# q transposed by VectorE blocks and DMA in place of TensorE, in a fused linear attention and two-MLP kernel

### Which function is being tuned?

```python
def _attn_ref(q, k, v):
    q_s = softmax(q, axis=-1)            # over the 64 elements of a head (eps 1e-9 in the sum)
    k_s = softmax(k, axis=2)             # over the 576 tokens
    kv = np.einsum('bhsd,bhse->bhde', k_s, v)
    return np.einsum('bhsd,bhde->bhse', q_s, kv)

def _moe_ref(x, w_in, w_out, alpha):
    h = x @ w_in
    g = np.maximum(h, 0.0) + alpha * np.minimum(h, 0.0)
    return g @ w_out

def _moe2_ref(x, w_in, w_out, g_ln):
    h = x @ w_in
    solu = h * softmax(h)
    ln = (solu - mean(solu)) / np.sqrt(var(solu) + 1e-06) * g_ln
    return ln @ w_out
```

### What was edited?

For batches 2 to 7 the main part of q is no longer transposed on TensorE. DVE turns the 32 by 32 blocks within each unit (`q_blocks`, units 1 and 2 at f = 12, units 3 and 4 at f = 13) from V into `stage`; SP stores each half (512 KB) to a DRAM scratch and, with both stores issued, reads it back into V's place in 16 DMAs (`turn_q`), which move the blocks to their partitions. ACT and DVE make qTh and qTl from there instead of from PSUM; ACT takes unit 1 at f = 14 instead of 13. The 64 remaining tokens stay on TensorE. The products X1 to X4 go into the banks m1 and m0 in turn, though the wait ahead of each for the copies of the one before it stays. The next k and v loads are issued after these DMAs, v after the last qTl. Batches 0 and 1 are as before (`first`, `by_pe`).

```diff
--- before.py
+++ after.py
@@ -47,6 +47,7 @@
     y_dram = nc.dram_tensor("y_scratch", (NC, KT, P, TOK), F32).ap()
     z_dram = nc.dram_tensor("z_scratch", (2, P, F2), F32).ap()
     xr_dram = nc.dram_tensor("xr_scratch", (P, KT, B, REM), F32).ap()
+    qz_dram = nc.dram_tensor("qz_scratch", (2, P, 2 * TOK), F32).ap()
     kx_dram = nc.dram_tensor("kx_scratch", (P, DM // 32), F32).ap()
 
     with ExitStack() as ctx:
...
@@ -265,10 +270,21 @@
                 return m0
             return ps_h[:, 1, :] if unit == 0 else ps_y[:, unit - 1, :]
 
-        def x_bank(unit, first):
+        def x_bank(unit, first, by_pe=False):
+            if by_pe:
+                return m1
             if not first:
-                return m1
+                return (m1, m0)[unit % 2]
             return ps_y[:, unit - 1, :]
+
+        qT = V[:, :, :, :].rearrange("p t h d -> p (t h d)")[:, 0:MAIN].rearrange("p (j n) -> p j n", j=KT)
+        qz = stage[:, :, :]
+
+        def by_block(buf):
+            return buf.rearrange("p (i t a) -> p t i a", i=4, t=TT)
+
+        def by_token(buf):
+            return buf.rearrange("p (t i a) -> p t i a", t=TT, i=4)
 
         def q_slot(j, first):
             if first and j >= 2:
...
@@ -344,6 +361,19 @@
                 sp.wait_ge(y_st, 64 * c)
                 sp.dma_start(kb4, kx_dram.rearrange("p n -> (p n)").unsqueeze(0).to_broadcast([P, TT * DM])
                              ).then_inc(kb_in, 16)
+
+            def turn_q(b):
+                for n in range(2):
+                    sp.wait_ge(qz_ok, 4 * (b - 2) + 2 * n + 2)
+                    sp.dma_start(qz_dram[n].rearrange("p (u c) -> p u c", u=2),
+                                 qz[:, 2 * n:2 * n + 2, :]).then_inc(qz_st[n], 16)
+                for n in range(2):
+                    sp.wait_ge(qz_st[n], 16 * (b - 1))
+                    for j in range(4):
+                        for u in range(2):
+                            sp.dma_start(qT[32 * j:32 * (j + 1), 2 * n + u, :].rearrange("b (i c) -> b i c", i=4),
+                                         qz_dram[n].rearrange("(i b) (u j c) -> u j b i c", i=4, u=2, j=4)[u, j]
+                                         ).then_inc(qz_in[n], 16)
 
             def store_xr(b):
                 sp.wait_ge(xr_ok, b + 1)
@@ -370,7 +400,7 @@
                 else:
                     sp.wait_ge(qn_ok, 3 * b)
                     load_heads(A, k, b, k_in)
-                    sp.wait_ge(qt_ps, 5 * b)
+                    sp.wait_ge(ql_ok, 4 * b)
                     load_v(b)
                     store_y(c - 1)
                     spread_kmax(c, b)
@@ -379,6 +409,8 @@
                 if first:
                     for u in range(22, 2 * NF):
                         load_w(u)
+                else:
+                    turn_q(b)
                 store_xr(b)
 
             chunk(0, first=True)
@@ -428,7 +460,7 @@
             w2i = w_in2.rearrange("(a p) n -> p a n", p=P)
             w2o = w_out2.rearrange("(a p) n -> p a n", p=P)
             half = NF2 // 2
-            sp.wait_ge(qt_ps, 5 * B)
+            sp.wait_ge(ql_ok, 4 * B)
             sp.dma_start(raw2[0].rearrange("p (a n) -> p a n", a=2), w2i[:, 0:2, :]).then_inc(w2v_in, 16)
             sp.wait_ge(xl_ok, 4 * NC)
             sp.wait_ge(xh_ok, 4 * NC)
@@ -610,17 +642,24 @@
                 nc.scalar.activation(kvh[0:D, :, 0:D], kvf[0:D, :, :], ACT.Copy)
                 nc.scalar.activation(kvh[D:P, :, D:P], kvf[D:P, :, :], ACT.Copy).then_inc(kvh_ok, 1)
 
-            def q_high(b, unit, first=False):
-                act.wait_ge(qt_ps, 5 * b + unit + 1)
+            def qr_copy(b, first=False):
+                act.wait_ge(qr_ps, b + 1)
                 if not first:
-
+                    act.wait_ge(x_ps, 4 * b)
+                nc.scalar.activation(qR[:, :, :].rearrange("p a s -> p (a s)"), q_bank(0, first)[:, 0:KT * REM],
+                                     ACT.Copy).then_inc(qR_ok, 1)
+
+            def q_high(b, unit, first=False, by_pe=False):
+                if first or by_pe:
+                    act.wait_ge(qt_ps, 4 * b + unit)
+                    if not first:
+                        act.wait_ge(x_ps, 4 * b + (unit - 2 if unit >= 3 else 0))
+                    nc.scalar.activation(q_slot(unit - 1, first)[0], q_bank(unit, first), ACT.Copy).then_inc(qh_ok, 1)
+                else:
+                    act.wait_ge(qz_in[(unit - 1) // 2], 128 * (b - 1))
                     act.wait_ge(x_ps, 4 * b + (unit - 2 if unit >= 3 else 0))
-                bank = q_bank(unit, first)
-                if unit == 0:
-                    nc.scalar.activation(qR[:, :, :].rearrange("p a s -> p (a s)"), bank[:, 0:KT * REM],
-                                         ACT.Copy).then_inc(qR_ok, 1)
-                else:
-                    nc.scalar.activation(q_slot(unit - 1, first)[0], bank, ACT.Copy).then_inc(qh_ok, 1)
+                    nc.scalar.activation(by_token(q_slot(unit - 1, first)[0]), by_block(qT[:, unit - 1, :]),
+                                         ACT.Copy).then_inc(qh_ok, 1)
 
             def xr_copy(b, first=False):
                 act.wait_ge(xr_ps, b + 1)
...
@@ -704,17 +743,20 @@
                     if f == 11:
                         q_exp(b, 2, A)
                     if f == 12:
-                        q_high(b, 0)
+                        qr_copy(b)
+                    if first and f == 13:
+                        q_high(b, 1, by_pe=True)
                     if f == 13:
-                        q_high(b, 1)
                         xr_copy(b)
                     if f == 14:
-                        q_high(b, 2)
+                        if not first:
+                            q_high(b, 1)
+                        q_high(b, 2, by_pe=first)
                 if prepare:
                     for j in range(KT):
-                        x_high(b, j)
+                        x_high(b, j, by_pe=first)
                         if j < 2:
-                            q_high(b, j + 3)
+                            q_high(b, j + 3, by_pe=first)
 
             chunk(0, first=True)
             chunk(1, second=True)
@@ -922,14 +964,25 @@
                     dve.wait_ge(qn_ok, 3 * b)
                 nc.vector.reciprocal(stat(qr, piece), stat(qe, piece)).then_inc(qr_ok, 1)
 
-            def q_low(b, unit, first=False):
+            def q_low(b, unit, first=False, by_pe=False):
                 dve.wait_ge(qh_ok, 4 * b + unit)
                 hi, lo = q_slot(unit - 1, first)
-                nc.vector.tensor_tensor(lo, q_bank(unit, first), hi.bitcast(F32), ALU.subtract).then_inc(ql_ok, 1)
-
-            def x_low(b, j, first=False):
+                if first or by_pe:
+                    nc.vector.tensor_tensor(lo, q_bank(unit, first), hi.bitcast(F32), ALU.subtract).then_inc(ql_ok, 1)
+                else:
+                    nc.vector.tensor_tensor(by_token(lo), by_block(qT[:, unit - 1, :]), by_token(hi.bitcast(F32)),
+                                            ALU.subtract).then_inc(ql_ok, 1)
+
+            def q_blocks(b, half):
+                dve.wait_ge(qn_ok, 3 * b + 2 + half)
+                for u in range(2 * half, 2 * half + 2):
+                    src = V[:, :, :, :].rearrange("p t h d -> p (t h d)")[:, 0:MAIN].rearrange(
+                        "p (t u j b) -> p u j t b", t=TT, u=KT, j=4)[:, u]
+                    nc.vector.transpose(qz[:, u, :].rearrange("p (j t a) -> p j t a", j=4, t=TT), src).then_inc(qz_ok, 1)
+
+            def x_low(b, j, first=False, by_pe=False):
                 dve.wait_ge(xh_ok, 4 * b + j + 1)
-                nc.vector.tensor_tensor(xl[:, j, :], x_bank(j + 1, first), xh[:, j, :].bitcast(F32), ALU.subtract).then_inc(xl_ok, 1)
+                nc.vector.tensor_tensor(xl[:, j, :], x_bank(j + 1, first, by_pe), xh[:, j, :].bitcast(F32), ALU.subtract).then_inc(xl_ok, 1)
 
             def w_low(u):
                 dve.wait_ge(w_hi, u + 1)
@@ -1001,15 +1054,22 @@
                     if f == 11:
                         q_sum(b, 1, A)
                         q_sum(b, 2, A)
+                    if f == 12 and not first:
+                        q_blocks(b, 0)
                     if f == 13:
-                        q_low(b, 1)
+                        if first:
+                            q_low(b, 1, by_pe=True)
+                        else:
+                            q_blocks(b, 1)
                     if f == 14:
-                        q_low(b, 2)
+                        if not first:
+                            q_low(b, 1)
+                        q_low(b, 2, by_pe=first)
                 if prepare:
                     for j in range(KT):
-                        x_low(b, j)
+                        x_low(b, j, by_pe=first)
                         if j < 2:
-                            q_low(b, j + 3)
+                            q_low(b, j + 3, by_pe=first)
 
             chunk(0, first=True)
             with dve.Fori(1, B - 1) as c:
...
```

(33 more changed lines are left out.)

### What does the profiler show before the change?

The page is one execution under the profiler, slowest core; times in us unless marked ns, Lnnn a source line. Parts: engine busy times, 40 slices in busy tenths (PEclk is TensorE's granted clock), DMA queues, the critical chain, the costliest instruction groups (busy, mean ns, idle before and its releaser), DMA issues.

```text
span 1281.7 us, 16928 instructions
## 1 busy us (share of the span) xinstructions
PE 1269.4 (99%) x6277; PEld 1046.2 (82%) x6277; DVE 692.6 (54%) x965; ACT 387.3 (30%) x625; POOL 347.3 (27%) x289
## 2 busy tenths in 40 slices
PE   7999999999999999999999999999999999999998
PEld 6788888888888888888888888888888888888887
DVE  7865744644744644644644323346655555555553
ACT  4333212212222222222222212123544444444432
POOL 5333233233233234234234222222211111111110
PEclk9999999999999999999999999999999999999999
DMA  8543311311311311311310101210654444444432
GB/s 205 141 120 81 89 37 51 93 37 44 100 37 41 103 37 41 103 37 41 103 37 4 66 1 38 94 59 32 197 164 140 140 146 147 145 141 147 147 123 75
DMA packets 136017, 114.82 MB, mean 90 GB/s; under 512 B 56856, under 2 KB 117808, under 8 KB 135088
## 3 DMA queue, kind: packets, MB, share of 16 engines
q1 hardware_dynamic: 135936, 114.37, 30.2%
q10 hardware_dynamic: 48, 0.01, 0.0%
HBM read 76.03 MB, written 38.32 MB: 89 GB/s over the span
## 4 chain that ended last, share of the span: by engine, by line
PE 98%; DVE 1%; DMA 0%; issue 0%; POOL 0%; ACT 0%; DVEq 0%
PE ps_h L1202 10%; PE ps_y L1220 10%; PE ps_y L1218 10%; PE ps_y L1219 10%; PE ps_h L1204 10%; PE ps_h L1203 10%; PE ps_y L1339 5%; PE ps_y L1338 5%; PE ps_y L1340 5%; PE ps_h L1269 3%; PE ps_m L1273 3%; PE ps_m L1269 3%; PE ps_h L1273 3%; PE ps_m L1268 3%; PE ps_h L1268 3%; PE ps_m L1128 2%
## 5 line engine op out<-in xcount | busy, mean ns | idle before, releaser
L528 POOL TENSOR_TENSOR gl<-tg,gh 128x512 fp32r<-128x512 f32 x144 | 193.8, 1346 | 586.0 <-ACT gh L647 586.0
L647 ACT ACTIVATE gh<-tg 128x512 fp32r<-128x512 f32 x144 | 91.0, 632 | 598.4 <-PE ps_y L1220 432.3
L945 DVE TENSOR_SCALAR tg<-ps_h,acols 128x512 f32<-128x512 f32 x144 | 107.8, 748 | 242.2 <-PE ps_h L1204 240.7
L1202 PE MATMUL ps_h<-xh,W 128*128 128x512 f32 x576 | 227.5, 395 | 0.1
L1218 PE MATMUL ps_y<-gh,WO 128*128 128x512 f32 x576 | 225.3, 391 | 0.0
L1204 PE MATMUL ps_h<-xh,W 128*128 128x512 f32 x576 | 224.5, 390 | 0.0
L1220 PE MATMUL ps_y<-gh,WO 128*128 128x512 f32 x576 | 224.4, 390 | 0.0
L1203 PE MATMUL ps_h<-xl,W 128*128 128x512 f32 x576 | 224.3, 389 | 0.0
L1219 PE MATMUL ps_y<-gl,WO 128*128 128x512 f32 x576 | 224.2, 389 | 0.0
L1202 PEld LDWEIGHTS ps_h<-xh,W 128*128 128x128 f32 x576 | 108.1, 188 | 23.5 <-DVE W L936 0.5
L1204 PEld LDWEIGHTS ps_h<-xh,W 128*128 128x128 f32 x576 | 108.1, 188 | 23.0
(11 more groups left out here) (163 smaller groups left out, 1641.0 us busy)
## 6 DMA issues: line engine op xcount, KB each, us to landing
z_scratch<-zb SPq DMA_DIRECT2D x35, 512.0 KB, 2.6
zt<-z_scratch SPq DMA_DIRECT2D x140, 128.0 KB, 3.0
y_scratch<-stage SPq DMA_DIRECT2D x36, 256.0 KB, 3.1
A<-k_dram SPq DMA_DIRECT2D x16, 512.0 KB, 5.0
V<-v_dram SPq DMA_DIRECT2D x32, 256.0 KB, 4.7
out_dram<-ost SPq DMA_DIRECT2D x32, 256.0 KB, 2.3
A<-q_dram SPq DMA_DIRECT2D x14, 512.0 KB, 4.7
stage<-kx_scratch SPq DMA_DIRECT2D x6, 1024.0 KB, 4.6
```

The source lines that it names most:

```text
L528: nc.gpsimd.tensor_tensor(gl[:, f % 2, :], tg[:, f % 2, :], gh[:, f % 2, :].bitcast(F32), ALU.subtract).then_inc(gl_ok, 1)
L945: nc.vector.tensor_scalar(tg[:, f % 2, :], ps_h[:, f % 2, :], 0.0, slope[:, f:f + 1], ALU.min, ALU.mult).then_inc(t_ok, 1)
L1202: nc.tensor.matmul(o, W1[:, f, 0, a, :], xh[:, a, :], start=(a == 0), stop=False)
```

### How fast was the old version?

| | |
|---|---|
| median of 3 runs | 1283.23 us (1282.59 to 1283.57) |
| the profiled execution | 1283.55 us, its span 1281.7 us |
| TensorE busy | 1269.4 us (99%) |
| VectorE, ScalarE, GpSimd busy | 692.6 (54%), 387.3 (30%), 347.3 us (27%) |
| granted TensorE clock in the mean | 1.00 |
| chain of waits that ended last | TensorE 98%, VectorE 1% |
| DMA | 114.82 MB, mean 90 GB/s |

### Faster or slower?

The edit saved 0.5% of the run time.

| | before | after |
|---|---|---|
| median | 1283.23 us (1282.59 to 1284.28, 5 runs) | 1277.05 us (1276.15 to 1277.35, 5 runs) |
| span of the profiled execution | 1281.7 us | 1274.3 us |
| X1 of chunk 4 to X1 of chunk 5 | 96.88 us | 95.76 us |

The ratio is 0.995, with a 95% interval of 0.9935 to 0.9964: the kernel is faster by 6.2 us, 0.5%. The spans differ by 7.4 us, but 0.5 of it stands before the change acts: the X1 of chunk 0, which has no changed work ahead of it, starts at 119.77 us instead of 120.31. In the kernels of this study it starts anywhere between 119.6 and 120.3 us, so half a microsecond between two kernels says nothing of the change.

The account below looks back on a forecast made before the run. The prediction took TensorE to bound the kernel, so work removed from it returns unless a new wait arises: 1283.2 - 10.5 (transposes) + 2 (waits) = 1274.7 us, between 1271.5 and 1279.5 us 8 times in 10.

Parts of the forecast that it names:

- TensorE bounds, and the gain is what is taken off it: Whole kernel: TensorE, busy 99% of the span, bounds it; time taken off returns in full unless a new wait replaces it.
- Removed work: TensorE, batches 2 to 7: four transpose units of 0.44 us in each of six batches go, 10.5 us less.
- The way of q through VectorE and DRAM stays off the path: Before X1 and X3: q's halves land at about 600 and 603.5 us, 2 to 4 us in time, less 0.6 for copies.
- X2 and X3 wait for the copies of the product before: Tail of each chunk: copies end 2.20 us after X1 starts, nine matmuls take 2.04; 0.2 us twice a batch, 2 us.
- The two banks do not help, because the waits are kept: X1 to X4: alternating two banks gains nothing, as each product still waits for the copies of the one before.
- The way to end slower (late reads): Sixteen reads: 0.6 us each to issue, nearly 6 to land; X3 waits over 2 us a batch; 1287 us; slower 0.06.

### Why was the prediction right, and where it was off?

**What sets the result.** The measured 1277.05 us are 6.2 us less than before, because TensorE sheds about 11.5 us of transposes and gives back about 5 us in waiting. In the tail of a chunk it makes the next chunk's x in four products, X1 to X4, of three matmuls each; X2 and X3 wait for ScalarE's and VectorE's copies of the product just before. The proof is one run: with that wait alone relaxed, so that each product waits for the copies of the one before the last, the kernel took 1271.65 us. The forecast was 1274.7 us, between 1271.5 and 1279.5. It had two terms too small, and they pull opposite ways: 1.0 us more was removed and 3.4 us more was waited, so that the sum is only 2.4 us off. That it came this near is in part luck.

**TensorE bounds, and the gain is what is taken off it: right.** The transposes went, and nothing else took their place on TensorE but the wait.

**Removed work, forecast as 24 units of 0.44 us, 10.5 us: right in kind, 1 us small.** In the kernel with the relaxed wait a chunk takes 94.97 us from X1 to X1 against 96.88 before, 1.91 us less; six of them make 11.5 us, which is the difference of the medians (1283.12 - 1271.65 = 11.5). The chain's rows gave a unit (four transposes) as 0.44 us. Read from the starts of the matmuls around it, one costs 0.45 us: its four transposes take 0.36, the first matmul behind it holds TensorE for 0.31 us instead of 0.227, and the one ahead of it for 0.235. The remaining 0.1 us a chunk is a slightly slower pitch of the matmuls behind a transpose (0.233 us in places). In all, X2 started 2.52 us after X1 before the change, and with the unit gone and the wait relaxed 2.04 us: 0.48 us for this unit.

**The way of q through VectorE and DRAM stays off the path, with 2 to 4 us to spare: right.** With the block transposes, stores and reads left out (and x made from q as it stands, untransposed), the kernel took 1276.72 us instead of 1277.05, and with the wait relaxed besides, 1271.21 instead of 1271.65. In the batch looked at, the last read has landed at 598.4 us at the latest, and X3, the first product that needs the second half of q, starts at 603.60: over 5 us, where the forecast had 603.5 and about 608. ScalarE makes its copy of units 1 and 2 from 594.16 us on, 4.65 us before X1; without the way through DRAM it is 4.64 us. So its own order sets when it takes q, and not q's arrival. The two differences, 0.3 and 0.4 us, are as large as those in how long the unchanged start took.

**X2 and X3 wait for the copies of the product before, forecast as 0.2 us each, 2 us in all: right in kind, and the term that was mis-sized.** It measured 4.8 us in the trace (0.8 us a batch) and 5.4 us between the medians with and without it. The forecast took the copies to be done 2.20 us after X1 starts, and they are: 600.32 + 0.69 - 598.81 = 2.20 us. What it left out is what comes after them. X2 starts only 0.14 us later, so that 0.17 us of waiting became 0.30; and the matmul behind X2 follows after 0.31 us instead of 0.227, another 0.08. With the wait relaxed, where TensorE doesn't stop, it follows after 0.23. X3 lost the same 0.38; a slightly slower pitch behind each stop makes it 0.8 us a batch. The trace shows X2's weights held back together with its matmul (loaded 0.03 us ahead of it, where those of the matmul before had 0.22 us); that this is what costs the 0.08 us is likely, but no run shows it. The Trainium skill, "Perfetto Trace Analysis", section "Tensor Engine Instruction (MATMUL, LD_WEIGHTS)", states that a matmul's profiled start comes after its semaphores are satisfied, and that their propagation lies outside the profiled windows; the 0.14 us between VectorE's end and X2's start, which the chain of waits calls "issue", agree.

**The two banks do not help, because the waits are kept: right.** With all products in one bank the kernel took 1276.18 us, no more than with two, and the products stood at the same distances. The Trainium skill, "Perfetto Trace Analysis", section "Matmuls", says that independent matmul groups should rotate through PSUM banks so that the copies of one overlap the next group's matmuls. Here the trace agrees only where the waits follow the banks: rotation alone brought nothing (1277.05 us against 1276.18 in one bank), rotation with the wait for the copies of the group before the last 5.4 us.

**The way to end slower (late reads) did not come about:** the sixteen reads took SyncE 7.96 us, 0.50 us each and not 0.6, and a read took 2.0 us to land, 2.8 at the most, not nearly 6.

### What carries over to other kernels?

Work taken from between a producer and a consumer on the bottleneck engine was also what hid a wait: before taking it away, measure the loop from the matmul through its copies to the next matmul, semaphores and restart included (here 2.34 us), and compare it with the matmuls that are left in between (here nine, 2.04 us). Before the change 2.52 us stood there, so of the 0.48 us that the unit between X1 and X2 had cost, less than 0.2 came back. Here a second bank was worth nothing until the wait in front of it was loosened by one step as well. Where matmuls overlap in the trace, such waits show in the distances between starts, in the chain of waits and in the idle time of the weight loads (here twelve times 0.5 us), not in the idle time of the matmuls.

### What was not expected of the hardware?

- A stopped TensorE loses more than the wait. The second matmul behind the wait starts 0.30 to 0.31 us after the first instead of 0.227, at every X2 and X3. It is much the same behind a transpose or another change of form (0.31 to 0.34 us).
- VectorE's transpose of 32 by 32 blocks, from V with runs of 32 elements, took 0.69 us for 128x512, no longer than the 0.71 us of the one in the kernel before that reads its 512 elements in a row.
- TensorE kept its pitch beside more DMA traffic. In the 14 us in which q goes out and back (581 to 595 us in the kernel with the relaxed wait) the DMAs moved 156 GB/s in the mean, and 94 GB/s with q's left out; a chunk took 94.97 us with either.
